# Low part of the inner hidden rows moved 1,952 bytes up, scaled rows placed around it

## The chip, the cores and the metric

The kernel runs on one core of a Trainium2 chip. The metric is the time of one execution on the device in microseconds; each kernel is run several times and the median is compared. Engines are named as in the profile: PE (TensorE), DVE (VectorE), ACT (ScalarE), POOL (GpSimd), SP (SyncE).

## The reference

Three parts follow each other, all in float32. The first is a retention attention with causal decay. The second is a gated feed-forward network, a product of two up projections, 512 to 1536 columns, and a down projection. The third is a top-1 mixture of 8 experts:

```python
x = attn_out.transpose(0, 2, 1, 3).reshape(2304, 512)
x = ((x @ w_a) * (x @ w_b)) @ w_out                  # 512 -> 1536 -> 512
logits = x @ w_gate + modality_bias[modality_id]     # 8 experts
e_idx, gate_w = argmax(logits), softmax(logits)[e_idx]
for e in range(8):                                   # 512 -> 1024 -> 512
    h = np.maximum(x[e_idx == e] @ w1[e], 0.0)
    out[e_idx == e] = gate_w[e_idx == e] * (h @ w2[e])
```

## The kernel before

Rows (tokens) are handled in tiles of 128. For float32 accuracy each operand of a large product is split into a high part (rounded to float32r) and a low part (what is left), and each product is made of three: high by high, high by low, low by high. In the trace a name that ends in `h` or `wh` is a high part, one that ends in `l` or `wl` a low part.

In the third part the tokens of an expert are gathered in units of `OPEN` = 3 tiles, 384 rows: here "groups". The first is the leading group; it is written out by itself and overlaps with the making of the plan (which rows go where) on DVE. After it come, for these inputs, five inner groups in loops (`unit(u, loads)`), and one last tile by itself (`rest(u)`, "the single tile"). A group runs so:

- `up`: for each of 8 chunks j of hidden columns, 12 matmuls (`up_product`, L262): weights stationary, 384 columns of x rows moving. ACT writes the high part of the hidden rows (L1864), DVE the low part (L1927).
- `rows_transposed` (L310): 12 transposes of the next group's gathered rows, with ACT and DVE splitting them.
- `down_tile` for each tile i of 3: 24 matmuls (`products`, L2042). Hidden rows are stationary, at columns 128 i of chunk j, and 512 columns of weights are moving. For each j the order is (high, weights high), (high, weights low), (low, weights high).
- DVE scales the result into `y[i % 2]` (`gate`, L1940) and POOL stores it by an indirect DMA (`store`, L1836). A buffer of y is used anew when its store has landed; tile i = 2 waits for the scaling of tile 0 (`bank_free`).
- ACT and DVE convert quarters of the next expert's weights from `expert_raw` to the high and low parts of `expert_whl` (`split_high` L236, `split_low` L242), when the plan says so, between the other work. SP loads the raw quarters.

Buffers are put at fixed byte offsets in each partition by `Experts.at(name, shape, offset)`; all of them are counted from one base. Those that matter:

| what | offset before | length |
|---|---|---|
| `expert_whl`, weights, 2 buffers x 4 quarters x (high, low) | 0 | 131072; parts of 8192 |
| `hT_leadh`, `hT_leadl` (leading group; in the second weight buffer) | 65536 and 77824 | 12288 each |
| `hTh` of the inner groups (`Z`) | 131072 | 12288 |
| single tile: `h`, `hTh`, `hTl` (in the same place as `hTh` of the groups) | 131072, 135168, 139264 | 2 x 2048 each |
| gathered rows `xg1`, `xg2` | 143360 and 145440 | 2080 each |
| small routing tensors, "low" region (`LOW`) | from 147520, at most to 153696 | |
| `hTl` of the inner groups (`GATE`) | 153696 | 12288 |
| `y0`, `y1` | 165984 and 168032 | 2048 each |
| raw weights, places 0 and 1 (`FREE`) | 170080 and 178272 | 8192 each |
| `xTh`, `xTl` of the inner groups and the single tile (`X2`) | 195040 and 201184 | 6144 each |

The name `hTh` or `hTl` stands in the trace for the buffers of the inner groups and for those of the single tile alike; the single tile's are the last 24 products, from 770.8 us on. A column of `hT` of chunk j and tile i begins at 4 (384 j + 128 i) bytes in its part; the moving weights of chunk j begin at 2048 (j mod 4) in theirs.

The order of the work is the order written in each engine's program; there is no planner, and engines wait for each other by semaphores.

Of the kernel before, what the change touches and what calls it, by code (L numbers as in the profile page):

```python
# [13 lines left out]
P = 128  # L14
# [6 lines left out]
DM = H * D  # L21
# [9 lines left out]
KF = F // P  # L31
# [16 lines left out]
WIDE = OPEN * P  # L48
# [81 lines left out]
class Experts:  # L130
# [3 lines left out]
    X, RAW, W, HID, X2_ODD, X2T, GATE, FREE, SMALL, X2 = (  # L134
        0, 73728, 86016, 110592, 129024, 141408, 153696, 170080, 188544, 195040)

    Z, LOW = 131072, 147520

    def __init__(self, nc, sb, sem, bank, ident):

        self.iota = sb("iota", [P, P], BF16)
        self.tile_no = sb("tile_no", [P, ST], BF16)
        self.place = sb("place", [P, 2, NT], BF16)
        self.slot_token = sb("slot_token", [P, OPEN * (UNITS + 1)], I32)
        self.one_a = sb("one_a", [P, E])
        self.open_a = sb("open_a", [P, E])
        self.lead_a = sb("lead_a", [P, E])
        self.order_a = sb("order_a", [1, 1], I32)
        self.gates = sb("gates", [P, OPEN * (UNITS + 1)])
        self.take = sb("take", [P, OPEN], I32)  # L150
        self.put = sb("put", [P, 1], I32)
        self.wg = sb("wg", [P, KD, E])
        self.mod_i = sb("mod_i", [P, NT, 2], I32)
        self.bias_sb = sb("bias_sb", [P, MOD * E])
        self.base = (nc.sbuf_base + 31) // 32 * 32

        def at(name, shape, offset, dt=F32):
            return nc.alloc_sbuf_tensor_at(name, shape, dt, offset=self.base + offset)

        self.at = at  # L160


        self.whl = at("expert_whl", [P, 2, QUARTERS, 2, QW], self.X, F32R)


        self.raw = [at(f"expert_raw{n}", [P, QW], self.FREE + 4 * QW * n if n < 2 else self.GATE + 4 * QW * (n - 2))
                    for n in range(QUARTERS)]


        at_hot = self.FREE + 4 * QW  # L170
        self.hot = [at(f"hot{i}", [P, P], at_hot + 256 * i, BF16) for i in range(NT)]
        at_hot += 256 * NT
        self.known = {}
        for name, shape, dt in (("cnt", [P, KNOWN + 1, E], F32), ("w", [P, KNOWN, E], F32), ("rank", [P, KNOWN], F32),
                                ("rank_i", [P, KNOWN], I32), ("row_i", [P, KNOWN], I32), ("row", [P, KNOWN], F32)):
            self.known[name] = at(f"known_{name}", shape, at_hot, dt)
            at_hot += 512
        assert at_hot <= self.FREE + 8 * QW


        def three(name, *offsets):
            return [at(f"{name}{i}", [P, ROW], offset) for i, offset in enumerate(offsets)]

        def split_rows(name, shape, high, low):
            return tuple(at(f"{name}{part}", shape, offset, F32R) for part, offset in (("h", high), ("l", low)))

        half = 4 * KD * WIDE
        self.xg = (three("xg_lead", self.FREE + 8 * QW, self.FREE, self.FREE + 2080),
                   three("xg", self.FREE + 8 * QW, self.Z + 12288, self.Z + 12288 + 2080))
        self.xT = (split_rows("xT_lead", [P, KD, WIDE], self.X2_ODD, self.X2_ODD + half),  # L190
                   split_rows("xT", [P, KD, WIDE], self.X2, self.X2 + half))
        self.hT = (split_rows("hT_lead", [P, KF, WIDE], 65536, 65536 + 2 * half),
                   split_rows("hT", [P, KF, WIDE], self.Z, self.GATE))
        self.y = [at(f"y{i}", [P, DM], self.GATE + 2 * half + 2048 * i) for i in range(2)]
        self.ps_h, self.ps_y, self.ps_x, self.routing = bank[0:4], bank[4:6], (bank[7], bank[6]), bank[6]

        self.s_quarter = [sem(f"s_quarter{i}") for i in range(QUARTERS)]
        self.s_cnt_a = sem("s_cnt_a")
        self.s_order_a = sem("s_order_a")
        self.s_hot_a = sem("s_hot_a")  # L200
        self.s_hotused_a = sem("s_hotused_a")
        self.s_slot_a = sem("s_slot_a")
        self.s_clean = sem("s_clean")
        self.s_take = sem("s_take")
        self.s_wh = sem("s_ewh")
        self.s_wl = sem("s_ewl")
        self.s_xg = sem("s_xg")
        self.s_gt = sem("s_gt")
        self.s_xt = sem("s_xt")
        self.s_xh = sem("s_exh")  # L210
        self.s_xl = sem("s_exl")
        self.s_up = sem("s_up")
        self.s_low = sem("s_low")
        self.s_hot = sem("s_hot")
        self.s_cnt_b = sem("s_cnt_b")
        self.s_passed = sem("s_passed")
# [1306 lines left out]
def routed_experts(block, sb, sem, bank, cst, ident, onehot, ones, strict, w1, w2, x2_rows, s_row, ex, out):  # L1523
# [3 lines left out]
    slot_token, gates, y = ex.slot_token, ex.gates, ex.y  # L1527
# [31 lines left out]
    places = {"low": ex.LOW, "high": ex.SMALL}  # L1559

    def small(name, shape, dt=F32, where="high"):
        size = 2 if dt == BF16 else 4
        for n in shape[1:]:
            size *= n
        t = ex.at(f"r_{name}", shape, places[where], dt)
        places[where] += (size + 31) // 32 * 32
        assert places["low"] <= ex.GATE and places["high"] <= ex.X2
        return t

    plan = small("plan", [1, 2 * OPEN * UNITS, 4], I32)  # L1570
    order = small("order", [1, RUNS], I32)
    experts_used = small("experts_used", [1, 1], I32)
    ends = small("ends", [1, 3], I32)
    r = {n: small(n, shape, dt, where) for n, shape, dt, where in (
# [667 lines left out]
```

## Time and profile before

| | |
|---|---|
| runs, us | 785.75, 786.4, 788.55 |
| median, us | 786.4 |
| profiled execution, us | 785.76 |
| its span, us | 783.9 |
| mean granted clock of PE in the span | 0.997 |
| PE busy / PE weight loads busy, us | 771.0 / 705.6 |
| DVE / ACT / POOL busy, us | 429.2 / 226.6 / 86.4 |
| matmuls | 4988 |

The span reaches from the first to the last instruction; the execution's own time is a little longer. Matmuls are pipelined: the listed end of a matmul lies after the start of the next, so that PE is listed as busy nearly all the time, and the pace of the work is read from the starts. "PEld" are loads of stationary tiles, which overlap with matmuls. An entry such as `hTh<-bank` names the buffer written and the one read; L2042 is line 2042 of the kernel.

### The profile page before, as it was taken

How to read it: one execution, taken by the hardware profiler on the slowest of the kernel's cores; microseconds unless marked ns; L12 is line 12 of the kernel's file. 1: busy time of each engine (PE TensorE's matmuls, PEld its weight loads, DVE VectorE, ACT ScalarE, POOL GpSimd, SP SyncE). 2: the span in 40 equal slices, each digit the busy share in tenths (PEclk: the TensorE clock that was granted, in tenths of full speed). 3: DMA queues.
4: the chain of work that ended last, by engine and by line, in shares of the span. 5: the costliest groups of instructions: out<-in, count | busy, mean ns of one | idle time of the engine just before them, and what ended most of it. 6: DMA issues, size and time to landing. Idle time of an engine off the chain costs nothing.

```text
span 783.9 us, 14661 instructions
## 1 busy us (share of the span) xinstructions
PE 771.0 (98%) x4988; PEld 705.6 (90%) x4989; DVE 429.2 (55%) x927; ACT 226.6 (29%) x425; POOL 86.4 (11%) x122
## 2 busy tenths in 40 slices
PE   8999999999999999999999999999999999999996
PEld 5888899999999999999999999999989898998984
DVE  3556543333333488888467888886773533443221
ACT  2333323222233223222234223234212330422110
POOL 2553000000000000000002000000022123030211
PEclk9999999999999999999999999999999999999998
DMA  9998141212122121212453221241224423150000
GB/s 209 228 236 161 55 156 46 80 41 80 46 76 70 52 81 40 80 41 80 135 176 99 63 79 41 80 164 39 82 66 164 147 96 107 36 179 13 29 27 16
DMA packets 101950, 72.45 MB, mean 92 GB/s; under 512 B 46350, under 2 KB 87438, under 8 KB 101776
## 3 DMA queue, kind: packets, MB, share of 16 engines
q1 hardware_dynamic: 82256, 51.44, 24.2%
q0 software_dynamic: 4544, 16.33, 6.1%
q10 hardware_dynamic: 15104, 4.08, 2.9%
q8 instruction: 28, 0.46, 0.2%
q14 instruction: 18, 0.15, 0.1%
HBM read 63.14 MB, written 9.74 MB: 93 GB/s over the span
## 4 chain that ended last, share of the span: by engine, by line
PE 97%; DMA 1%; DVE 0%; issue 0%; POOL 0%; ACTq 0%; POOLq 0%; DVEq 0%
PE wide L1387 38%; PE bank L1406 19%; PE bank L2042 14%; PE bank L262 13%; PE bank L723 2%; PE wide L788 2%; PE wide L755 2%; PE bank L778 1%; PE bank L688 1%; PE bank L693 1%; PE wide L310 1%; DMA k_nat<-in_k_dram 1%; PE wide L1418 1%; PE bank L399 1%; PE bank L736 0%
## 5 line engine op out<-in xcount | busy, mean ns | idle before, releaser
L1387 PE MATMUL wide<-x,wh 128*128 128x384 f32 x1136 | 289.6, 336 | 0.0
L1387 PEld LDWEIGHTS wide<-x,wh 128*128 128x128 f32 x1136 | 207.0, 188 | 6.0
L1387 PE MATMUL wide<-x,wl 128*128 128x384 f32 x568 | 190.9, 336 | 0.0
L1387 PEld LDWEIGHTS wide<-x,wl 128*128 128x128 f32 x568 | 106.6, 188 | 0.0
L1118 DVE TENSOR_TENSOR hid<-wide,a_sb 128x384 f32<-128x384 f32 x71 | 39.8, 561 | 98.9 <-PE wide L1387 58.2
L993 ACT ACTIVATE hh<-hid 128x384 fp32r<-128x384 f32 x72 | 37.8, 526 | 180.2 <-DVE hid L1118 171.5
L1406 PE MATMUL bank<-wh,hl 128*128 128x512 f32 x216 | 85.5, 396 | 0.0
L1406 PE MATMUL bank<-wl,hh 128*128 128x512 f32 x216 | 85.3, 395 | 0.0
L1406 PE MATMUL bank<-wh,hh 128*128 128x512 f32 x216 | 84.6, 392 | 0.0
L262 PE MATMUL bank<-xTh,expert_whl 128*128 128x384 f32 x320 | 82.4, 336 | 0.0
L2042 PE MATMUL bank<-expert_whl,hTh 128*128 128x512 f32 (+1 forms) x256 | 80.8, 397 | 0.0
L985 ACT ACTIVATE a_sb<-wide 128x384 f32<-128x384 f32 x71 | 34.9, 491 | 123.1 <-PE wide L1387 123.1
L1124 DVE TENSOR_TENSOR hl<-hid,hh 128x384 fp32r<-128x384 f32 x72 | 40.2, 559 | 44.2 <-ACT hh L993 44.2
L262 PEld LDWEIGHTS bank<-xTh,expert_whl 128*128 128x128 f32 x320 | 58.0, 188 | 0.3
L2042 PEld LDWEIGHTS bank<-expert_whl,hTh 128*128 128x128 f32 x256 | 47.7, 188 | 11.0
L1927 DVE SCALAR_TENSOR_TENSOR hTl<-bank,hTh 128x384 fp32r<-128x384 f32 x40 | 22.3, 558 | 62.0 <-ACT hTh L1864 59.1
L1096 DVE TENSOR_TENSOR wl<-raw,wh 128x512 fp32r<-128x512 f32 x70 | 45.3, 688 | 18.7 <-ACT wh L967 18.7
L262 PE MATMUL bank<-xTl,expert_whl 128*128 128x384 f32 x160 | 53.8, 336 | 0.0
L1137 DVE SCALAR_TENSOR_TENSOR unread<-x_odd,wg_all 128x512 f32<-128x512 f32 x48 | 53.5, 1169 | 0.0
L1137 DVE SCALAR_TENSOR_TENSOR unread<-x,wg_all 128x512 f32<-128x512 f32 x48 | 53.3, 1170 | 0.0
L2042 PE MATMUL bank<-expert_whl,hTl 128*128 128x512 f32 (+1 forms) x128 | 50.5, 395 | 0.0
L1406 PEld LDWEIGHTS bank<-wh,hl 128*128 128x128 f32 x216 | 40.5, 188 | 8.7
(300 smaller groups left out, 933.7 us busy)
## 6 DMA issues: line engine op xcount, KB each, us to landing
expert_raw<-in_moe_w_dram SPq DMA_DIRECT2D x12, 1024.0 KB, 5.4
raw<-in_moe_w_a_dram SPq DMA_DIRECT2D x36, 256.0 KB, 3.2
raw<-in_moe_w_b_dram SPq DMA_DIRECT2D x36, 256.0 KB, 3.7
raw<-in_moe_w_out_dram SPq DMA_DIRECT2D x36, 256.0 KB, 2.6
q_nat<-in_q_dram SPq DMA_DIRECT2D x16, 256.0 KB, 6.0
k_nat<-in_k_dram SPq DMA_DIRECT2D x28, 128.0 KB, 5.6
x_rows<-x POOLq DMA_DIRECT2D x2, 1548.0 KB, 6.9
v_nat<-in_v_dram ACTq DMA_DIRECT2D x22, 128.0 KB, 5.1
```

What stands on the lines that cost most here:

```text
L262: ins = pe.matmul(self.ps_h[j % 4][:, 0:WIDE], w, self.xT[not lead][part == 1][:, t, :], start=(n == 0), stop=(n == 3 * KD - 1), skip_grou ...
L723: last = pe.matmul(ps_S[h][:, P * c:P * c + P], qkT[m % 3][at, 1, cols], qkT[m % 3][at, 0, cols], start=True, stop=True)
L985: act.activation(a_sb[half][:, :], ps[:, 0:HALF], ACT.Copy).then_inc(s_ac, 1)
L993: act.activation(hh[par][:, half * HALF:half * HALF + HALF], hid[half][:, :], ACT.Copy).then_inc(s_hh, 1)
L1096: last = dve.tensor_tensor(wl[par][m][:, :], raw[par][m][:, :], wh[par][m][:, :].bitcast(F32), ALU.subtract)
L1118: dve.tensor_tensor(hid[half][:, :], ps[:, 0:HALF], a_sb[half][:, :], ALU.mult).then_inc(s_hid, 1)
L1124: dve.tensor_tensor(hl[par][:, at], hid[half][:, :], hh[par][:, at].bitcast(F32), ALU.subtract).then_inc(s_hl, 1)
L1137: dve.scalar_tensor_tensor(unread[:, i, :], rows_of(g)[:, i, 0:DM], 1.0, wg_all[:, :, bass.ds(e, 1)].rearrange("p d o -> p (d o)"), ALU.mu ...
L1387: last = pe.matmul(ps[:, 0:HALF], w[par][m][:, P * t:P * t + P], x[:, g, part, t, cols], start=(k0 == 0), stop=(k0 == 3 * KD - 1))
L1406: last = pe.matmul(bank[i][:, :], a[par][:, at], w[par][2][:, :], start=(start and n == 0), stop=(stop and n == 2), skip_group_check=True)
L1927: dve.scalar_tensor_tensor(ex.hT[not lead][1][:, j, :], ps_h[j % 4][:, 0:WIDE], 0.0, ex.hT[not lead][0][:, j, :].bitcast(F32), ALU.max, AL ...
L2042: ins = pe.matmul(ps, a, w, start=(first and made == 0), stop=(last and made == 3 * len(left) - 1))
```

## The change

The low part of the hidden rows of the inner groups is placed at a new constant `HIDDEN` = 155648. Before, it was at `GATE` = 153696. One of the two buffers of scaled rows is placed just below it (153600), the other just above it (167936). The bound for the small routing tensors follows. Instructions, their order, semaphores and transfers are as before.

```diff
-    Z, LOW = 131072, 147520
+    Z, LOW, HIDDEN = 131072, 147520, 155648
...
         self.hT = (split_rows("hT_lead", [P, KF, WIDE], 65536, 65536 + 2 * half),
-                   split_rows("hT", [P, KF, WIDE], self.Z, self.GATE))
-        self.y = [at(f"y{i}", [P, DM], self.GATE + 2 * half + 2048 * i) for i in range(2)]
+                   split_rows("hT", [P, KF, WIDE], self.Z, self.HIDDEN))
+        self.y = [at(f"y{i}", [P, DM], offset) for i, offset in enumerate((self.HIDDEN - 2048, self.HIDDEN + 2 * half))]
...
-        assert places["low"] <= ex.GATE and places["high"] <= ex.X2
+        assert places["low"] <= ex.HIDDEN - 2048 and places["high"] <= ex.X2
```

`half` is 4 KD WIDE = 6144.

## Rows read from the trace of the kernel before

**Rows 1.** The page: busy time of each engine (share of the span) and instructions.

```profile
PE 771.0 (98%) x4988; PEld 705.6 (90%) x4989; DVE 429.2 (55%) x927; ACT 226.6 (29%) x425; POOL 86.4 (11%) x122
```

**Rows 2.** Span of the core and mean granted clock.

```profile
core 0: 783.9 us, clock 0.997
```

**Rows 3.** Chain of waits, 540 to 784 us: start us, us, what.

```profile
607.48 16.74 PE bank L2042 x72
...
746.29 22.36 PE bank L2042 x96
```

**Rows 4.** Order of time on PE, first inner group: start us, us, instruction.

```profile
607.24 0.71 PE L2042 MATMUL bank<-expert_whl,hTh 128*128 128x512 f32 x2
...
610.11 0.63 PE L2042 MATMUL bank<-expert_whl,hTh 128*128 128x512 f32 x2
...
624.06 0.34 PE L262 MATMUL bank<-xTh,expert_whl 128*128 128x384 f32 x1
```

**Rows 5.** Order of time on PE, leading group, middle tile (24 matmuls).

```profile
577.12 0.62 PE L2042 MATMUL bank<-expert_whl,hT_leadh 128*128 128x512 f32 x2
...
582.33 0.39 PE L2042 MATMUL bank<-expert_whl,hT_leadl 128*128 128x512 f32 x1
```

**Rows 6.** Order of time on PE, second inner group, middle tile (24 matmuls).

```profile
647.60 0.62 PE L2042 MATMUL bank<-expert_whl,hTh 128*128 128x512 f32 x2
...
652.95 0.40 PE L2042 MATMUL bank<-expert_whl,hTl 128*128 128x512 f32 x1
```

**Rows 7.** Tiles, durations min/median/max ns: leading tile; inner groups; single tile's up.

```profile
L2042 PE MATMUL bank<-expert_whl,hT_leadh x16: 388/390/390, 577.1 to 582.1; 128*128 128x512 f32 x16
...
L2042 PE MATMUL bank<-expert_whl,hTl x120: 391/395/397, 607.8 to 762.6; 128*128 128x512 f32 x120
...
L2042 PE MATMUL bank<-expert_whl,xTh x16: 393/396/398, 762.9 to 768.0; 128*128 x16
```

**Rows 8.** Waits, us in total, times, longest: PE's from 589 us; others' from 570.

```profile
PE bank L2115 <- DVE h L1964: 0.6, 1, 0.6
...
ACT hTh L1864 <- PE bank L262: 96.6, 40, 14.0
...
DVE y L1940 <- PE bank L2042: 35.7, 9, 4.9
```

**Rows 9.** Order of time on PE, single tile's down products.

```profile
773.05 0.62 PE L2042 MATMUL bank<-expert_whl,hTh 128*128 x2
...
776.23 0.39 PE L2042 MATMUL bank<-expert_whl,hTl 128*128 x1
```

**Rows 10.** Windows: leading middle tile; end of the fifth group. Busy us by engine.

```profile
577.12:582.55 5.43, 5.43 (x25) 4.51 (x24) 4.82 (x21) 0.00 (x0) 3.85 (x5) 1.00 0.50 139
...
759.40:762.87 3.47, 3.47 (x16) 2.81 (x15) 0.00 (x0) 0.00 (x0) 1.03 (x2) 1.00 0.20 76
```

Its columns are length, PE, PEld, DVE, ACT and POOL busy with their instructions, granted clock, DMA share, GB/s.

**Rows 11.** Order of time on PE, end of the fifth group (15 matmuls between).

```profile
759.39 0.63 PE L2042 MATMUL bank<-expert_whl,hTh 128*128 128x512 f32 x2
...
762.87 0.63 PE L2042 MATMUL bank<-expert_whl,xTh 128*128 x2
```

**Rows 12.** Order of time on PE, leading group after the transposes (12 matmuls between).

```profile
586.51 0.71 PE L2042 MATMUL bank<-expert_whl,hT_leadh 128*128 128x512 f32 x2
...
589.36 0.34 PE L262 MATMUL bank<-xTh,expert_whl 128*128 128x384 f32 x1
```

**Rows 13.** Order of time on DVE and PE, first two inner groups.

```profile
614.36 0.75 DVE L1940 TENSOR_SCALAR y<-bank,gates 128x512 f32<-128x512 f32 x1
...
618.48 0.63 PE L2042 MATMUL bank<-expert_whl,hTh 128*128 128x512 f32 x2
...
647.44 2.29 DVE L242 TENSOR_TENSOR expert_whl<-expert_raw,expert_whl 128x2048 f32 x1 [3.25 <-ACT expert_whl L236]
```

**Rows 14.** Tiles, durations of up products: leading group; first inner group.

```profile
L262 PE MATMUL bank<-xT_leadh,expert_whl x47: 334/335/337, 558.8 to 570.8; 128*128 128x384 f32 x47
...
L262 PE MATMUL bank<-xTh,expert_whl x64: 335/336/339, 624.1 to 640.5; 128*128 128x384 f32 x64
```

## The prediction

> **What bounds the kernel.** I read the page first, then the chain of waits, then PE's order of time around the moved buffer, then what DVE, ACT and the queues have to spare. PE is busy for 771.0 of 783.9 us, at a mean granted clock of 0.997 [rows 1, 2]; DVE is at 55%. So the time of this kernel is a count of matmuls times the distance between their starts, and for an edit that adds and removes no instruction there are two questions: whether that distance changes, and whether PE has to wait where it did not.
>
> The duration that the profile gives a matmul overlaps with the next one; what counts is the distance between starts. Both are used below: 24 matmuls listed at 390 ns stand 227 ns apart [rows 5, 7], and matmuls listed at 395 stand 232 apart [rows 6, 7]. A difference of durations is a difference of distances.
>
> After 589 us the chain is a repetition: 96 products of 384 columns (up), 12 transposes, 72 products of 512 columns (down), five times over, and then a single tile. Its pieces give the down stage 16.74 us in each of the first four groups; the fifth is merged with 24 up products of the single tile [rows 3]. From 589 us on PE is listed with one wait, 0.6 us, in the single tile [rows 8]. The down stage of the first group reaches from 607.24 to 624.06, 16.82 us for 72 matmuls [rows 4].
>
> **What the edit moves.** The low part of the hidden rows (hTl of the groups) goes from 153696 to 155648, 1,952 up. The two buffers of scaled rows, y, were at 165984 and 168032 and come to 153600 and 167936. The bound of the small routing tensors is 96 bytes lower. No instruction, wait or transfer is added or removed, and no loop changes. What differs is this: the high part is at 131072, 32 times 4096, and the weights start at 0, their parts 8192 apart. The low part was 2,144 past a multiple of 4096, and is now at 38 times 4096. Both parts are read at the same column offset, 1536 j + 512 i, so that high and low of a product are now equal to within a multiple of 4096.
>
> **Does PE's distance depend on that?** The trace of before answers for other placements. The leading group has hidden rows of its own, at 65536 and 77824, 16 and 19 times 4096: the placement that the edit gives to the others. Its middle tile starts at 577.12, and its 24th product at 582.33: 23 distances in 5.21 us, 226.5 ns [rows 5]. The middle tile of an inner group goes from 647.60 to 652.95: 23 distances in 5.35 us, 232.6 [rows 6]. Durations say the same of all of them: 390 at most in the leading tile, 395 at the median over 120 low products of the groups [rows 7]. The single tile at the end has buffers of its own too, hTh and hTl at 135168 and 139264, 4096 apart. After nine matmuls it comes to 773.05, and then makes 14 distances in 3.18 us: 227.1 [rows 9]. The two placements with the multiple are 5.5 to 6 ns a matmul faster.
>
> Is it the placement, or who else is at work? In the leading tile DVE was busy for 4.82 of 5.43 us and POOL for 3.85, and PE kept to 227. From 759.40 to 762.87 DVE and ACT did nothing, and 15 matmuls of the fifth group took 3.48 us, 232 each [rows 10, 11]. So it is not the work beside it. The single tile's up products, whose x parts are 6,144 apart (2,048 past a multiple) and lie 2,528 past one from the weights, have 396 [rows 7]: slow as well. Placement fits every row. The mechanism no row shows; that the load of the next stationary tile and the running read of the moving one meet in the memory at some offsets is a guess.
>
> One rule of the Trainium skill speaks against it. Its page "TensorE: Matmul & The Clock Gate", section "Step-by-step: what each phase is for", has PE read SBUF through two independent ports, so that loading the next stationary tile takes nothing from the running matmul. By that rule no placement matters, the gain is zero and the time 786.4. The rows of this case differ by 5.5 to 6 ns where only names and places differ, so they do not bear it out here.
>
> **The sum.** After a break PE takes some matmuls to find its pace, at the aligned placement too. The leading group resumes after transposes at 586.51, and 12 matmuls later, at 589.36, has used 2.85 us [rows 12]. The first inner group uses 2.87 for its first 12, 607.24 to 610.11 [rows 4]. Gain there: 0.02 us. The other 60 took 13.95 us (610.11 to 624.06), 232.5 each; at 226.6 they take 13.60. Gain: 0.35. Together 0.37 a group; there are five groups alike [rows 3], so 1.85 us, on 360 of PE's 4988 matmuls. Bounds: above, the pace is found at once, and a group takes one first distance of 0.31 and 71 of 226.6, 16.40 us; that is 0.42 times five, 2.1 us. Below, it is never found, and the gain is zero. Of these I take the sum, since leading and single tile needed nine to twelve matmuls, and both got there.
>
> Does PE keep what it gains? It arrives 0.37 us sooner at the next up stage, and asks there for x rows and weights. Of the conversions of the next expert's weights the fourth ran on DVE at 647.44, for an up stage that begins after 658 [rows 13]: nine microseconds to spare. Tile 2 of a group waits for the y of tile 0, which DVE began at 614.36 and finished at 615.11, where tile 2 starts at 618.48 [rows 13]: 3.4 us to spare against 0.25 that PE comes sooner. ACT and POOL wait for PE in these stages, 96.6 us in 40 waits for the up products alone, and DVE 35.7 for the down products [rows 8], so they move up with it. The end hangs on PE by one scaling and one store behind the single tile, and moves up by the whole sum. The move of y costs nothing that I can name: a scaling of 128x512 took 0.75 us into either of its two old buffers [rows 13], and its writing lies beside PE's work.
>
> **The rivals.**
> - *No effect*: the inner pace is set by something that the leading group lacks, such as the loop that the groups run in. It gives 786.4. Against it stands the single tile, which runs in a loop too, with addresses from registers, and reaches 227 [rows 9].
> - *Only part*. ACT did nothing in the leading tile [rows 10], while conversions of weights (2.29 us each on DVE [rows 13], and before each one on ACT) fall into the down stages of four of the five groups, eight in all. If each throws PE back to 232 for as long as it and ACT's part last, some 4.2 us or 18 matmuls, it costs 18 times 5.9 ns, 0.11 us; eight cost 0.85. The gain is then 1.0 and the time 785.4.
> - *Slower*. DVE now writes hTl at places equal to those of the weights that PE reads in the up stage, and PE loses its pace there. By the full difference of the down stage, 5.9 ns (232.5 less 226.6), on each of 480 up products, it costs 2.8 us, less the 1.85: 787.35. It decides from 3.9 ns a product. Against it: the leading group's DVE writes its low part at such places already, and its up products have 335 ns, those of the inner groups 336 [rows 14].
> - *More*: the pace is found at once, 2.1 us, 784.3.
>
> **Numbers.** The profiled execution took 785.76 us, of which 1.9 lie outside its span of 783.9. The sum makes it 783.9 and the span 782.05. It was at the fast end of the runs (785.75, 786.4, 788.55); their median becomes 786.4 - 1.85, rounded to 784.5. Chances: this forecast 0.66, more 0.04, part 0.12, no effect 0.13, slower 0.05. The likeliest case's own range is 783.7 (the lowest run less 2.1) to 785.0 (a gain of 1.4). The range over the cases goes from 783.5 to 786.6: it takes in "part" and "no effect", with 0.2 for scatter at each end, since the runs of before differ by 2.8 us, more than the whole effect. A measurement of this kernel tells from no change about 0.5%, here 3.9 us, and every case above stays inside. Only what no row points at leads outside it: 0.03 on either side.
>
> **What the profile after would show.** Right: down products of the groups at 390 ns at the median where they had 395, down stages of 16.45 us, up products still at 336, no new wait of PE, a span shorter by 1.8 to 1.9, and the single tile's up products still at 396. "Part" shows 390 in the fifth group and 395 beside conversions; "slower" shows up products above 336; "no effect" 395 throughout. I am wrong if the 227 belongs to the surroundings of the leading group and not to its addresses, or if a wait for y or for weights appears.

## The result and the profile after

The kernel after took 783.58 us at the median of 11 executions (783.12 to 787.0), the kernel before beside it 785.89 (784.99 to 790.93). The ratio is 0.9972, with a 95% interval from 0.996 to 0.9984: some 2.2 us less, 1.3 to 3.1. That is less than the 0.5% which the prediction took to be what a measurement of this kernel can tell apart; still, the interval does not reach 1. A second set of 12 executions of the same kernel gave 0.9981, 0.9968 to 0.9995. The trace says more than the times here.

The chain of waits after (start us, us, what). Each down stage is 16.34 or 16.35 us long, where all four had 16.74 [rows 3]; the up stages of 96 products between them are the others.

```profile
607.34 16.34 PE bank L2043 x72
623.68 16.65 PE bank L263 x96
...
641.63 16.35 PE bank L2043 x72
...
675.94 16.34 PE bank L2043 x72
...
710.23 16.35 PE bank L2043 x72
```

Order of time on PE after: start of the first inner group's down stage, start of the up stage behind it, start of the last matmul of all.

```profile
607.10 0.71 PE L2043 MATMUL bank<-expert_whl,hTh 128*128 128x512 f32 x2
...
623.51 0.34 PE L263 MATMUL bank<-xTh,expert_whl 128*128 128x384 f32 x1
...
774.04 0.39 PE L2043 MATMUL bank<-expert_whl,hTl 128*128 x1
```

The stage takes 16.41 us, against 16.82 [rows 4]: 0.41 for each of five groups. From the first down product of the inner groups to the last matmul it is 774.04 - 607.10 = 166.94 us, against 776.23 - 607.24 = 168.99 [rows 4, 9]. Of the 2.2 us by which the span is shorter (781.7 against 783.9), 2.05 lie in this stretch. The other 0.14 were there before the first inner group began.

Tiles after, durations min/median/max ns: down products of the groups with the single tile, then the single tile's up products. PE's waits from 589 us, the only row, follow.

```profile
L2043 PE MATMUL bank<-expert_whl,hTh x256: 389/389/573, 607.1 to 773.8; 128*128 128x512 f32 x120, 128*128 x8
...
L2043 PE MATMUL bank<-expert_whl,xTh x16: 393/395/397, 760.7 to 765.9; 128*128 x16
```
```profile
PE bank L2116 <- DVE h L1965: 0.6, 1, 0.6
```

389 is the leading group's duration [rows 7]; the x products kept theirs. No wait came in.

### The profile page after: what moved, and what is told of

The parts are those of the page before. It is cut to its first block, busy times and chain, and to the rows that moved or that the text cites. A ratio compares the mean times of both kernels' runs of the same rounds, so it can differ in the third digit from the quotient of the medians.

```text
span 781.7 us, 14660 instructions
## 1 busy us (share of the span) xinstructions
PE 768.6 (98%) x4987; PEld 705.3 (90%) x4989; DVE 430.0 (55%) x927; ACT 226.7 (29%) x425; POOL 86.2 (11%) x122
## 4 chain that ended last, share of the span: by engine, by line
PE 96%; SPq 2%; DMA 1%; issue 0%; DVE 0%; POOL 0%; POOLq 0%; DVEq 0%
PE wide L1388 38%; PE bank L1407 19%; PE bank L2043 14%; PE bank L263 13%; PE bank L724 2%; PE wide L789 2%; PE wide L756 2%; PE bank L779 1%; PE bank L689 1%; PE wide L311 1%; PE bank L694 1%; SPq L501 1%; DMA q_nat<-in_q_dram 1%; PE wide L1419 1%; PE bank L400 1%
```

## The experiments

All are edits of the kernel after. What each part's place is to the moving weights is given as "so many bytes past" (a multiple of 4096); distances come from the first and last start of a middle tile (23 distances) in the order of time. In the single tile the last 14 distances are used. Starts are printed to 0.01 us, so a mean over 23 distances is good to some 0.4 ns and one over 14 to 0.7. Runs with one time given are single executions; there the trace is the evidence, not the time. Three points in a diff stand for lines left out. Where y or the low part moved, the bound of the small routing tensors stayed at 153600 (153664 in the second).

### Two thousand and forty-eight past, and the leading group put where the inner ones were

```diff
-    Z, LOW, HIDDEN = 131072, 147520, 155648
+    Z, LOW, HIDDEN = 131072, 147520, 157696
...
-        self.hT = (split_rows("hT_lead", [P, KF, WIDE], 65536, 65536 + 2 * half),
+        self.hT = (split_rows("hT_lead", [P, KF, WIDE], 65536 + 0, 65536 + 2 * half + 2144),
...
-        self.y = [at(f"y{i}", [P, DM], offset) for i, offset in enumerate((self.HIDDEN - 2048, self.HIDDEN + 2 * half))]
+        self.y = [at(f"y{i}", [P, DM], offset) for i, offset in enumerate((153600, 155648))]
...
-    hTl = [ex.at(f"hTl{i}", [P, 512], ex.Z + 8192 + 2048 * i, F32R) for i in range(2)]
+    hTl = [ex.at(f"hTl{i}", [P, 512], ex.HIDDEN + 96 + 2048 * i, F32R) for i in range(2)]
```

> The low part of the inner groups lies 2,048 past a multiple of 4096 from the high part (both scaled-row buffers below it), that of the leading group 2,144 past, that of the single tile 2,144 past. Theory 'pair' (high and low must be equal to within a multiple of 4096): all three slow, 232 ns a matmul, inner down stage 16.8 us, leading middle tile 5.34 us over 23 distances, single tile's last 14 distances 3.25 us; the span 2.0 to 2.5 us longer than after's 781.7. Rival 'coarse step' (equal to within 2048 is enough): inner groups stay at 16.4, the other two slow. Rival 'surroundings' (the leading group and the single tile are quick whatever the addresses): those two stay at 227.

Time 783.97 us, span 782.1. Chain of waits, then order of time in the leading middle tile:

```profile
607.66 16.34 PE bank L2043 x72
```
```profile
577.07 0.62 PE L2043 MATMUL bank<-expert_whl,hT_leadh 128*128 128x512 f32 x2
...
582.41 0.40 PE L2043 MATMUL bank<-expert_whl,hT_leadl 128*128 128x512 f32 x1
```

The inner groups keep 16.34 us: 2,048 is as good as 4096. The leading group, with the low part 2,144 past, makes 23 distances in 5.34 us, 232.2 ns, where it had 226.5 [rows 5]; the single tile's low durations go to 395. So the leading group owes its pace to its addresses and not to its surroundings. "Surroundings" is out, and so is "a multiple of 4096".

### Both parts off the weights by the same

```diff
-    Z, LOW, HIDDEN = 131072, 147520, 155648
+    Z, LOW, HIDDEN = 131136, 147584, 155712
...
-        self.hT = (split_rows("hT_lead", [P, KF, WIDE], 65536, 65536 + 2 * half),
+        self.hT = (split_rows("hT_lead", [P, KF, WIDE], 65536 + 2144, 65536 + 2 * half + 2144),
```

> High and low part stay equal to within a multiple of 4096, but both leave the weights' residue: by 64 bytes in the inner groups and the single tile, by 2,144 in the leading group. Theory 'pair': all at 227 ns, down stages 16.4 us, leading middle tile 5.21 us, span 781.7 as after. Rival 'weights' (each part must be a multiple of 4096 from the weights): all at 232, down stages 16.8 us, leading middle tile 5.34, span 784. Rival 'small step of the weights' (a residue of 64 is harmless, 2,144 is not): only the leading group slow.

Time 786.33 us, span 784.4. Chain of waits, then order of time in an inner middle tile:

```profile
607.57 16.80 PE bank L2043 x72
```
```profile
613.01 0.63 PE L2043 MATMUL bank<-expert_whl,hTh 128*128 128x512 f32 x2
...
618.37 0.40 PE L2043 MATMUL bank<-expert_whl,hTl 128*128 128x512 f32 x1
```

5.36 us over 23 distances, 233 ns, slower than before the change; the leading tile had 234.3. High and low part are equal to within 4096 here and it does not help. My theory "pair" falls. What is left is where each stationary part lies to the moving weights; the runs below test that.

### The scaled rows around it, the low part 96 past

```diff
-    Z, LOW, HIDDEN = 131072, 147520, 155648
+    Z, LOW, HIDDEN = 131072, 147520, 155744
...
-        self.hT = (split_rows("hT_lead", [P, KF, WIDE], 65536, 65536 + 2 * half),
+        self.hT = (split_rows("hT_lead", [P, KF, WIDE], 65536 + 0, 65536 + 2 * half + 512),
...
-        self.y = [at(f"y{i}", [P, DM], offset) for i, offset in enumerate((self.HIDDEN - 2048, self.HIDDEN + 2 * half))]
+        self.y = [at(f"y{i}", [P, DM], offset) for i, offset in enumerate((153600, 168032))]
...
-    hTl = [ex.at(f"hTl{i}", [P, 512], ex.Z + 8192 + 2048 * i, F32R) for i in range(2)]
+    hTl = [ex.at(f"hTl{i}", [P, 512], ex.HIDDEN - 96 + 1024 + 2048 * i, F32R) for i in range(2)]
```

> Scaled rows lie around the low part as in the kernel after, but the low part of the inner groups is 96 bytes past a multiple of 4096, that of the leading group 512 past, that of the single tile 1,024 past. Theory 'pair': all three at 232 ns, inner down stage 16.8 us, span 784. Rival 'step of 512' (a multiple of 512 is enough, since columns move by 512 anyway): leading group and single tile stay at 227, inner groups slow. Rival 'scaled rows' (the gain came from the move of y and not of the low part): inner groups stay at 16.4 us.

Time 785.07 us, span 783.2. Chain of waits, then the leading tiles' durations from 576.5 to 582.5:

```profile
606.79 16.74 PE bank L2043 x72
```
```profile
L2043 PE MATMUL bank<-expert_whl,hT_leadh x18: 389/389/389, 576.4 to 582.1; 128*128 128x512 f32 x18
```

With y around the low part as after (`y0` in the same place, `y1` 96 higher) and the low part 96 past, the stage is 16.74 us again, to the hundredth what it was before: the move of y gives nothing. 512 past is quick (leading group), 1,024 past too (single tile, 389 ns). Pair theory fails once more, the step is at most 512.

### The base of all buffers, and 128 past

```diff
-        self.base = (nc.sbuf_base + 31) // 32 * 32
+        self.base = (nc.sbuf_base + 31) // 32 * 32 + 96
...
-    hTl = [ex.at(f"hTl{i}", [P, 512], ex.Z + 8192 + 2048 * i, F32R) for i in range(2)]
+    hTl = [ex.at(f"hTl{i}", [P, 512], ex.HIDDEN + 128 + 2048 * i, F32R) for i in range(2)]
```

> The kernel after with the base of all placed buffers 96 bytes up, so that every distance between them stays; and the single tile's low part 128 past a multiple of 4096. Theory 'residue to the weights' (each stationary part must lie at a multiple of some step from the moving weights; the runs so far have 64 and 96 slow, 512 quick): inner groups and leading group keep 227 ns, down stages 16.4 us. Rival 'absolute place' (the address itself must have a certain residue): both go to 232, 16.8 us. The single tile tells whether 128 is a multiple of the step: 227 or 232.

Time 782.93 us, span 781.0. Chain of waits, then the last low products of the single tile:

```profile
606.49 16.35 PE bank L2043 x72
```
```profile
L2043 PE MATMUL bank<-expert_whl,hTl x4: 397/397/401, 771.3 to 773.4; 128*128 x4
```

The addresses of weights, hidden, x and scaled rows all moved by 96 and the groups stay quick: it is the distance between the buffers, not the address. 128 past is slow.

### Sixty-four, 128 and 256 past

```diff
-    Z, LOW, HIDDEN = 131072, 147520, 155648
+    Z, LOW, HIDDEN = 131072, 147520, 155712
...
-        self.hT = (split_rows("hT_lead", [P, KF, WIDE], 65536, 65536 + 2 * half),
+        self.hT = (split_rows("hT_lead", [P, KF, WIDE], 65536 + 0, 65536 + 2 * half + 128),
...
-        self.y = [at(f"y{i}", [P, DM], offset) for i, offset in enumerate((self.HIDDEN - 2048, self.HIDDEN + 2 * half))]
+        self.y = [at(f"y{i}", [P, DM], offset) for i, offset in enumerate((153600, 168000))]
...
-    hTl = [ex.at(f"hTl{i}", [P, 512], ex.Z + 8192 + 2048 * i, F32R) for i in range(2)]
+    hTl = [ex.at(f"hTl{i}", [P, 512], ex.HIDDEN - 64 + 256 + 2048 * i, F32R) for i in range(2)]
```

> Low part past a multiple of 4096 by 64 in the inner groups, by 128 in the leading group, by 256 in the single tile; high parts as after. Theory 'residue to the weights': inner groups at 232 to 233, 16.8 us. If the step is 128, leading group and single tile stay at 227; if 256, the leading group goes to 232; if 512, both do.

Time 788.32 us, span 786.4; some 3 us of that belong to a fall of PE's clock before the inner groups, which the last section shows. Chain of waits, then order of time at the end of the single tile:

```profile
610.48 16.64 PE bank L2043 x72
```
```profile
775.61 0.62 PE L2043 MATMUL bank<-expert_whl,hTh 128*128 x2
...
778.79 0.39 PE L2043 MATMUL bank<-expert_whl,hTl 128*128 x1
```

64 past: 16.64 us, 231 ns a matmul. 128 past in the leading middle tile: 231 too. 256 past in the single tile: the last 14 distances in 3.18 us, 227.1, what it had at 4096 [rows 9]. The step is 256: 128 is slow in two tiles (this one and the single tile of the run before), and 256 is quick in the one tile that had it.

### The high part alone

```diff
-    Z, LOW, HIDDEN = 131072, 147520, 155648
+    Z, LOW, HIDDEN = 131072, 147520, 155680
...
-        self.hT = (split_rows("hT_lead", [P, KF, WIDE], 65536, 65536 + 2 * half),
+        self.hT = (split_rows("hT_lead", [P, KF, WIDE], 65536 + 64, 65536 + 2 * half + 4096),
...
-        self.y = [at(f"y{i}", [P, DM], offset) for i, offset in enumerate((self.HIDDEN - 2048, self.HIDDEN + 2 * half))]
+        self.y = [at(f"y{i}", [P, DM], offset) for i, offset in enumerate((153600, 167968))]
...
-    hTh = [ex.at(f"hTh{i}", [P, 512], ex.Z + 4096 + 2048 * i, F32R) for i in range(2)]
-    hTl = [ex.at(f"hTl{i}", [P, 512], ex.Z + 8192 + 2048 * i, F32R) for i in range(2)]
+    hTh = [ex.at(f"hTh{i}", [P, 512], ex.Z + 4096 + 64 + 2048 * i, F32R) for i in range(2)]
+    hTl = [ex.at(f"hTl{i}", [P, 512], ex.HIDDEN - 32 + 2048 * i, F32R) for i in range(2)]
```

> Inner groups: low part 32 past. Leading group and single tile: the high part 64 past, the low part on the weights' residue. Theory 'residue to the weights': one part off is enough, whichever; the leading group and the single tile at 232 or more (two of three products have the high part), the inner groups at 232 too. Rival 'low part only': the leading group and the single tile at 227. Rival 'a step of 32': the inner groups stay at 227.

Time 785.87 us, span 784.0. Chain of waits, then order of time in the leading middle tile:

```profile
607.28 16.78 PE bank L2043 x72
```
```profile
576.66 0.63 PE L2043 MATMUL bank<-expert_whl,hT_leadh 128*128 128x512 f32 x2
...
582.03 0.39 PE L2043 MATMUL bank<-expert_whl,hT_leadl 128*128 128x512 f32 x1
```

Low part 32 past in the inner groups: slow, 16.78. High part 64 past with the low part in place: 5.37 us, 233.5 ns. Either part off is enough. For the high part alone 64 is the only offset tried.

### The feed-forward part

```diff
-    a_sb = [ex.at(f"a_sb{i}", [P, HALF], ex.HID + 1536 * i) for i in range(2)]
-    hid = [ex.at(f"hid{i}", [P, HALF], ex.HID + 3072 + 1536 * i) for i in range(2)]
-    hh = [ex.at(f"hh{i}", [P, GT], ex.HID + 6144 + 3072 * i, F32R) for i in range(2)]
+    a_sb = [ex.at(f"a_sb{i}", [P, HALF], ex.HID + 6144 + 1536 * i) for i in range(2)]
+    hid = [ex.at(f"hid{i}", [P, HALF], ex.HID + 9216 + 1536 * i) for i in range(2)]
+    hh = [ex.at(f"hh{i}", [P, GT], ex.HID + 3072 * i, F32R) for i in range(2)]
```

> The kernel after, and in the feed-forward part hh and a_sb, hid change places, so that hh and hl are 12,288 apart and not 6,144. Nothing else changes. Theory 'pair': its 648 down products, in runs of nine, find the quick pace after 3 to 6 of the nine and go from a mean distance of 232.5 to about 229; 2 to 3.5 us less than after, 780.0 to 781.5, ratio to before 0.993 to 0.995. Rival 'runs too short' (the pace is not found in nine matmuls): same as after, 783.6, ratio 0.997.

783.66 us at the median of 12, ratio 0.9974 (0.9958 to 0.999): the kernel after. Its page, costliest groups, has the durations of the kernel after, 396, 395 and 391, unchanged:

```profile
L1407 PE MATMUL bank<-wh,hl 128*128 128x512 f32 x216 | 85.5, 396 | 0.0
L1407 PE MATMUL bank<-wl,hh 128*128 128x512 f32 x216 | 85.3, 395 | 0.0
L1407 PE MATMUL bank<-wh,hh 128*128 128x512 f32 x216 | 84.5, 391 | 0.0
```

My expectation missed, and the runs above say why: hh, hl and the weights are multiples of 256 apart (of 512 even) in either order. There was nothing to put right. The part is slow for another reason. The median distances over its 69 runs of nine, from the order of time, are 229, 233, 236, 224, 231, 236, 228, 233, 231 ns in before, after and this kernel alike (one of them by 1 ns less in the last two), 231.6 in the mean. That is the series that the well-placed leading group shows before it settles at 227 after about ten matmuls; a run of nine ends first.

There is one exception: near the end of the part 18 products follow each other without a break. Its first, tenth and last start in the kernel after:

```profile
537.81 0.39 PE L1407 MATMUL bank<-wh,hh 128*128 128x512 f32 x1
...
539.89 0.39 PE L1407 MATMUL bank<-wh,hh 128*128 128x512 f32 x1
...
541.71 0.39 PE L1407 MATMUL bank<-wh,hl 128*128 128x512 f32 x1
```

Nine distances take 2.08 us, 231 each, and the eight behind them 1.82 us, 227 each. So these buffers reach the quick pace once the run is long enough. An estimate from these rows: joining all runs of nine in pairs would bring 34 times 9 products from 231.6 to 227, some 1.5 us. What it would cost elsewhere was not tried.

### The x rows

```diff
     X, RAW, W, HID, X2_ODD, X2T, GATE, FREE, SMALL, X2 = (
-        0, 73728, 86016, 110592, 129024, 141408, 153696, 170080, 188544, 195040)
+        0, 73728, 86016, 110592, 129024, 141408, 153696, 170080, 188544, 195072)
```

> The kernel after with the x rows of the inner groups and of the single tile (and x2 of the feed-forward part) 32 bytes up, from 195040 to 195072, a multiple of 512 from the weights. Theory 'residue to the weights': the single tile's 24 up products, where x is stationary, go from 233.3 ns to 227, 0.15 us less; the up products of the groups, where x is moving over 384 columns, stay at 173 to 174; the time is 783.4, not to be told from after. Rival 'the pair of high and low' (x parts are 6,144 apart): the single tile's up products stay at 233.

784.38 us at the median of 12 (783.07 to 786.8), ratio 0.9978 (0.9964 to 0.9992). Four of the 12 have the lower mean clock (0.993 or 0.994) that the last section is about. Tiles, durations of the single tile's up products:

```profile
L2043 PE MATMUL bank<-expert_whl,xTh x16: 389/389/389, 764.1 to 769.1; 128*128 x16
```

They fall from 395 to 389, distances from 233 to 227, 0.15 us less over 24. But each up stage of the groups, where x is moving, is a little longer, by the chain 16.67 us against 16.64 or 16.65. The extra 0.02 us lie in the first six distances of the stage (second stage of the groups: 171, 175, 178, 185, 175, 182 ns against 178, 174, 173, 173, 174, 173); behind them both have 173.3.

```profile
626.96 16.67 PE bank L263 x96
```

From the first inner down product to the last matmul it is 166.905 us in all against 166.946, so that 0.04 is left.

### The smallest move

```diff
-    Z, LOW, HIDDEN = 131072, 147520, 155648
+    Z, LOW, HIDDEN = 131072, 147520, 153600
...
-        self.y = [at(f"y{i}", [P, DM], offset) for i, offset in enumerate((self.HIDDEN - 2048, self.HIDDEN + 2 * half))]
+        self.y = [at(f"y{i}", [P, DM], offset) for i, offset in enumerate((self.HIDDEN + 2 * half, self.HIDDEN + 2 * half + 2048))]
```

with the x rows at 195072 as above.

> The smallest move that the runs so far allow, the low part 96 bytes down to 153600 (600 times 256) with both scaled-row buffers behind it as before, and the x rows 32 bytes up to 195072 (762 times 256). Theory 'a step of 256 from the weights': all down products of the third part and the single tile's up products at 227 ns; down stages 16.4 us; 0.1 to 0.15 us less than after, 783.4 where the clock does not fall; ratio to before 0.997. Rival 'a step of 4096': down stages at 16.8 us, ratio 0.9997.

> The kernel after, unchanged, beside the other one on the same chip: 783.6, ratio to before 0.997; down stages 16.4 us.

| | median of 12, us | range | ratio to before | interval |
|---|---|---|---|---|
| low part 96 down, x rows in place | 783.9 | 783.35 to 787.07 | 0.9969 | 0.9957 to 0.9982 |
| the kernel after | 784.43 | 783.06 to 787.39 | 0.9981 | 0.9968 to 0.9995 |

The median of before beside them was 786.29. Chain of waits of the first:

```profile
607.95 16.35 PE bank L2043 x72
```

Ninety-six bytes down do what 1,952 up did, with both scaled-row buffers where they were to each other. It is no second test of the step: 153600 is 2,048 past a multiple of 4096, and 195072 a multiple of 512, which the runs before had found quick. The intervals of the two overlap; the stretch from the first inner down product on is 166.91 us against 166.95. It is no better version that can be measured, only a simpler one.

What all placements gave, by the bytes that a part is past a multiple of 4096 from the weights:

| placement of the low part, of the high part | distance, ns |
|---|---|
| 0, 256, 512, 1,024, 2,048 past; high 0 | 226.6 to 227.1 |
| 64 or 128 past; high 0 | 231 |
| 32, 96 or 2,144 past; high 0 | 232 to 234 |
| 64 past both, 2,144 past both | 233, 234.3 |
| 0; high 64 past | 233.5 |
| x rows of the single tile, both parts 224 past a multiple of 256 | 233.3 |
| the same, both parts at a multiple of 256 | 226.7 |

## Why the prediction was right

- *PE's spacing sets the time, and nothing waits.* Right: PE's list of waits is the one row of 0.6 us as before, and 2.05 of the 2.2 us are spacing.
- *The leading group's pace goes with its placement.* Right, and shown both ways: inner groups put in that placement took its 227 ns, and the leading group with the low part 2,144 past took their 232. The single tile followed its placement each time too.
- *The rival "part".* It did not come: behind the settling every distance of the five down stages is 226 or 227 ns, with the eight conversions of weights running beside them.
- *227 in place of 232.5 on 60 matmuls a group.* The mechanism was right and the size a little small. The sum had 12 matmuls at the old pace behind each break, from the leading group [rows 12]. In the kernel after, the first group was at 227 from its fourth distance on, the second from its seventh. A stage took 16.41 us where the sum had 16.45, and the five gave 2.05 where it had 1.85. This is the case that I called "more" and gave 0.04; the error is 0.04 us a group. The 12 were taken from the leading group, but the length of a settling is not fixed (last section), and in the trace of before the inner groups, which never settled, could not show theirs. The other 0.14 us of the span came before the inner groups and are not from the edit's path; the starts at 607 us of the other runs vary by more.
- *The number.* The forecast was 784.5 and the measured median 783.58: inside the range over the cases (783.5 to 786.6) by only 0.08, and just below the likeliest case's own range (783.7 to 785.0). Of the 0.9 us between, 0.5 is that the runs of before beside it had a median of 785.89 and not 786.4, 0.2 is the settling, and the rest lies within the scatter of the runs. That it stayed inside the range is in part luck; that each stage lost 0.4 us is not.
- *Placement as a multiple of 4096 from high part and weights.* The edit says so and I took it over as my theory "pair". It asks for more than is needed: 256 is the step, and the comparison is to the weights. Part of that was to be seen in the rows of before: the single tile's second halves lie 2,048 past a multiple of 4096 and were quick [rows 9], and column offsets of 512 put stationary tiles at eight residues of 4096 in any case. I read neither.
- *Differences of durations are differences of distances.* Right for the down products; wrong for the up products of the groups when x moved. Those are listed at 334 in place of 336 ns while their settled distance stayed at 173.3 and the stage grew from 16.65 to 16.67 us.
- *No cost by y, no collision of DVE's writes.* Right: up products kept 336 ns, and y moved with the low part off place gave exactly the old 16.74.
- *The rule of the Trainium skill.* Its page "TensorE: Matmul & The Clock Gate", section "Step-by-step: what each phase is for", gives PE two independent SBUF read ports, so that loading the next stationary tile takes nothing from the running matmul. What the prediction drew from it, that no placement matters, is not borne out for these products: the same 72 matmuls took 16.41 or 16.82 us by the distance of their two operands' addresses alone. Whether it is the load that disturbs the running matmul, or something else that depends on that distance, no run shows. Nor does one show why the products of 384 columns with stationary weights and x 224 past stay at 173 ns.

## What to carry to other kernels

Where PE is the bound and matmuls run back to back, read the distance of starts, not the duration, and compare groups of equal shape: 2% between them that no engine's work explains can be the byte offset of their operands. Here float32r stationary tiles that lie a multiple of 256 bytes from the 512-column operand that streams beside them took 227 ns a product where other placements took 231 to 234; one odd 96-byte offset of a buffer cost 2 us. It shows only in runs that are longer than the settling, 3 to 10 matmuls here. Before such a rule is taken over, scan it: a tile that runs once with its buffer moved gives a clean answer in one execution.

## What was not expected of the hardware

- The same series of distances (235, 233, 236, 224, 231, 236, 228, 232, 231, then 227) comes back after a break in quite different places, and its length differs, 3 to 10 matmuls, with identical code and data: shorter settlings are the tail of the series (231, 236, 228, 233, 230, or 232, 231), and the single tile's first half had the short one in one execution of the kernel after and the whole of it in another. What picks the entry is open. At an unfavourable offset it never ends: the inner groups of before went through 231, 228, 231, 236, 232, 235, 233, 235, 232 over and over, to 1 or 2 ns.
- In some executions PE's granted clock falls once to 1.2 GHz, at the start of the leading group. Windows of the run with the x rows (length, busy PE, PEld, DVE, ACT, POOL, granted clock, DMA share, GB/s):

```profile
553.30:556.50 3.20, 3.20 (x14) 3.20 (x15) 0.00 (x0) 0.00 (x0) 0.00 (x0) 0.50 0.00 0
556.50:559.70 3.20, 3.20 (x11) 3.20 (x12) 2.51 (x12) 0.73 (x2) 0.60 (x1) 0.51 0.00 0
```

  The same windows of the kernel after have 23 and 34 matmuls at 1.00:

```profile
553.30:556.50 3.20, 3.20 (x23) 3.20 (x22) 1.53 (x9) 0.62 (x2) 0.00 (x0) 1.00 0.00 0
556.50:559.70 3.20, 3.20 (x34) 3.04 (x33) 2.12 (x11) 0.49 (x1) 0.86 (x1) 1.00 0.29 112
```

  PE came from products of 8 columns between transposes (L1419) and the first up products, and it had made the same ones in the kernel after, where the clock did not fall. From the first up product of the leading group (551.50 us there, 551.39 in the kernel after) to the first inner down product (610.36, 607.10) it is 58.86 us against 55.71: the fall costs some 3.1 us, more than the change of this case gave. Two traces show it, this one and that of the run with 64, 128 and 256 past. Executions with a mean granted clock of 0.992 to 0.995, taken for the same, make most of the scatter above: of 11 after, one (787.0, 0.993), and the other ten lie between 783.12 and 784.86. What starts it is open.
